# Decay products of a chunked linear attention by levels of multiplies instead of scans

## The diff under test

`prod` is no longer made by four scans (one per pair of heads) but in 7 levels over all pairs at once. At level l, in every group of 2·2^l positions, the right half is multiplied by the last value of the left half; each level works on half of the 512 columns, and level 0 also copies the even columns. Levels 0 to 3 stay in the slot of "product" and levels 4 to 6 move to the next slot, "product_end". `inv` is now the reciprocal of every fourth column of `prod` and three multiplies with alpha of 128 columns each, instead of one reciprocal column per pair and four scans of 127. Unit 2 (in `FIRST_PLAN`) has its product on GpSimd, in a space of its own; `FIRST_PLAN` is reordered. The `zeros` buffer and its memset go.

```diff
-BLOCK_STAGES = {0: "product", 2: "inverse", 3: "scores", 4: "mix", 5: "turn"}
+BLOCK_STAGES = {0: "product", 1: "product_end", 2: "inverse", 3: "scores", 4: "mix", 5: "turn"}
-FIRST_PLAN = [("product", 0), ("inverse", 0), ("product", 1),
-              ("scores", 0), ("inverse", 1), ("mix", 0), ("product", 2), ("inverse", 2), ("scores", 1), ("turn", 0),
+FIRST_PLAN = [("product", 0), ("product_end", 0), ("inverse", 0), ("product", 2), ("product_end", 2), ("product", 1),
+              ("scores", 0), ("product_end", 1), ("inverse", 1), ("mix", 0), ("inverse", 2), ("scores", 1), ("turn", 0),
               ("mix", 1), ("scores", 2), ("turn", 1), ("mix", 2), ("turn", 2)]
+BY_POOL = 2
...
-        def decay(eng, turn, u):
-            al = qka_of(u)[0:ROWS, 2]
...
-            for h in range(PAIRS):
-                eng.tensor_tensor_scan(prod[0:ROWS, h], al[:, h], zeros[0:ROWS], 1.0, ALU.mult, ALU.add).then_inc(product_done, 1)
...
+        def product_stages(eng, turn, u, levels):
...
+            for level in levels:
+                half = 1 << level
+                x, y = (t.rearrange("p h t -> p (h t)").rearrange("p (n two s) -> p n two s", two=2, s=half)
+                        for t in (out if level else qka_of(u)[0:ROWS, 2], out))
+                count = product_of(u, level)[1]
+                if level == 0:
+                    eng.tensor_copy(y[:, :, 0], x[:, :, 0]).then_inc(first, 1)
+                else:
+                    eng.wait_ge(done, at(turn, LEVELS * UPT, count))
+                if level == 1:
+                    eng.wait_ge(first, at(turn, UPT, count // LEVELS + 1))
+                left = x[:, :, 0, half - 1:half].to_broadcast(x[:, :, 1].shape)
+                eng.tensor_tensor(y[:, :, 1], x[:, :, 1], left, ALU.mult).then_inc(done, 1)
...
                 for stage, j in plan:
                     u = first_unit + j
+                    if stage == "product" and u == BY_POOL:
+                        product_stages(pool, turn, u, range(0, LEVELS))
                     if stage == "inverse":
                         scale_q(turn, u)
...
-                nc.vector.reciprocal(inv[0:ROWS, :, CHUNK - 1], prod[0:ROWS, :, CHUNK - 1]).then_inc(inv_begun, 1)
-                dve.wait_ge(inv_begun, at(turn, UPT, u + 1))
-                for h in range(PAIRS):
-                    nc.vector.tensor_tensor_scan(inv[0:ROWS, h, CHUNK - 2::-1], al[:, h, CHUNK - 1:0:-1],
-                                                 zeros[0:ROWS, 0:CHUNK - 1], inv[0:ROWS, h, CHUNK - 1:CHUNK],
-                                                 ALU.mult, ALU.add).then_inc(inv_done, 1)
...
+                pr, al, iv = (x.rearrange("p h (n four) -> p (h n) four", four=4)
+                              for x in (prod_of(u)[0:ROWS], qka_of(u)[0:ROWS, 2], inv[0:ROWS]))
+                nc.vector.reciprocal(iv[:, :, 3], pr[:, :, 3]).then_inc(inv_done, 1)
+                for i in (2, 1, 0):
+                    dve.wait_ge(inv_done, at(turn, 4 * UPT, 4 * u + 3 - i))
+                    nc.vector.tensor_tensor(iv[:, :, i], iv[:, :, i + 1], al[:, :, i + 1], ALU.mult).then_inc(inv_done, 1)
...
-                    if stage == "product":
-                        decay(dve, turn, u)
+                    if stage == "product" and u != BY_POOL:
+                        product_stages(dve, turn, u, range(0, 4))
+                    if stage == "product_end" and u != BY_POOL:
+                        product_stages(dve, turn, u, range(4, LEVELS))
...
-            nc.vector.memset(zeros[:], 0.0).then_inc(zeros_set, 1)
```

More of the change, by code:

```diff
@@ L50 @@
 AHEAD = 2
+LEVELS = CHUNK.bit_length() - 1
 SECOND = BLOCKS * FT
-BLOCK_STAGES = {0: "product", 2: "inverse", 3: "scores", 4: "mix", 5: "turn"}
+BLOCK_STAGES = {0: "product", 1: "product_end", 2: "inverse", 3: "scores", 4: "mix", 5: "turn"}
 BLOCK_PLAN = [[(BLOCK_STAGES[f - 4 * j], j) for j in range(UPB) if f - 4 * j in BLOCK_STAGES] for f in range(FT)]
-FIRST_PLAN = [("product", 0), ("inverse", 0), ("product", 1),
-              ("scores", 0), ("inverse", 1), ("mix", 0), ("product", 2), ("inverse", 2), ("scores", 1), ("turn", 0),
+FIRST_PLAN = [("product", 0), ("product_end", 0), ("inverse", 0), ("product", 2), ("product_end", 2), ("product", 1),
+              ("scores", 0), ("product_end", 1), ("inverse", 1), ("mix", 0), ("inverse", 2), ("scores", 1), ("turn", 0),
               ("mix", 1), ("scores", 2), ("turn", 1), ("mix", 2), ("turn", 2)]
+BY_POOL = 2
 SPARE = 2
@@ L102, in build_program @@
         ident = sb("ident", [P, P])
-        zeros = sb("zeros", [P, CHUNK])
         h_ps = [ctx.enter_context(nc.psum_tensor(f"h_ps{i}", [P, 512], F32)) for i in range(2)]
@@ L125, in build_program @@
         product_done = sem("product_done")
-        zeros_set = sem("zeros_set")
-        inv_begun = sem("inv_begun")
+        first_done = sem("first_done")
+        pool_product_done = sem("pool_product_done")
+        pool_first_done = sem("pool_first_done")
         last_kept = sem("last_kept")
@@ L163, in v_of, with prod_of @@
             return spare[:, 3 * PAIRS * CHUNK:3 * PAIRS * CHUNK + D_MODEL] if u == SPARE else v_sb[:, u % 2]
+        def prod_of(u):
+            if u != BY_POOL:
+                return prod
+            return y_all[:, BLOCKS - 3].rearrange("p m t -> p (m t)")[:, 0:PAIRS * CHUNK].rearrange(
+                "p (h t) -> p h t", h=PAIRS)
         def scores_bank(u, e):
@@ L175, in out_bank, with product_of @@
             return y_ps[2] if u in (1, 2) else t_ps
-        def decay(eng, turn, u):
-            al = qka_of(u)[0:ROWS, 2]
[L179 to L185, removed]
-            for h in range(PAIRS):
-                eng.tensor_tensor_scan(prod[0:ROWS, h], al[:, h], zeros[0:ROWS], 1.0, ALU.mult, ALU.add).then_inc(product_done, 1)
+        def product_of(u, levels):
+            if u == BY_POOL:
+                return pool_product_done, levels
+            return product_done, LEVELS * (u - (u > BY_POOL)) + levels
+        def product_stages(eng, turn, u, levels):
+            done, first = (pool_product_done, pool_first_done) if u == BY_POOL else (product_done, first_done)
+            out = prod_of(u)[0:ROWS]
+            if levels[0] == 0:
+                if u == 0:
+                    eng.wait_ge(alpha_loaded, 32)
+                else:
+                    eng.wait_ge(loaded_of(u), at(turn, 48 * UPB, loads_of(u)))
+                if u != BY_POOL:
+                    ge(eng, q_scaled, turn, UPT, u)
+                    ge(eng, k_scaled, turn, UPT, u)
+                    ge(eng, last_kept, turn, UPT, u)
+            for level in levels:
[5 more added lines that the diff above has]
+                    eng.tensor_copy(y[:, :, 0], x[:, :, 0]).then_inc(first, 1)
+                else:
+                    eng.wait_ge(done, at(turn, LEVELS * UPT, count))
[3 more added lines that the diff above has]
+                eng.tensor_tensor(y[:, :, 1], x[:, :, 1], left, ALU.mult).then_inc(done, 1)
         def loaded_of(u):
@@ L308, in scale_q @@
                 pool.wait_ge(loaded_of(u), at(turn, 48 * UPB, loads_of(u)))
-                pool.wait_ge(product_done, at(turn, PAIRS * UPT, PAIRS * (u + 1)))
+                done, count = product_of(u, LEVELS)
+                pool.wait_ge(done, at(turn, LEVELS * UPT, count))
                 q = qka_of(u)[0:ROWS, 0]
-                nc.gpsimd.tensor_tensor(q, q, prod[0:ROWS], ALU.mult).then_inc(q_scaled, 1)
+                nc.gpsimd.tensor_tensor(q, q, prod_of(u)[0:ROWS], ALU.mult).then_inc(q_scaled, 1)
             def hidden_lo(turn, s):
@@ L472, in inverse @@
             def inverse(turn, u):
-                al = qka_of(u)[0:ROWS, 2]
-                dve.wait_ge(product_done, at(turn, PAIRS * UPT, PAIRS * (u + 1)))
+                done, count = product_of(u, LEVELS)
+                dve.wait_ge(done, at(turn, LEVELS * UPT, count))
                 if u > 1:
                     ge(dve, state_done, turn, 2 * STATES, 2 * states_before(u - 1))
-                nc.vector.tensor_copy(p_last[0:ROWS, u % 2], prod[0:ROWS, :, CHUNK - 1]).then_inc(last_kept, 1)
-                nc.vector.reciprocal(inv[0:ROWS, :, CHUNK - 1], prod[0:ROWS, :, CHUNK - 1]).then_inc(inv_begun, 1)
-                dve.wait_ge(inv_begun, at(turn, UPT, u + 1))
-                for h in range(PAIRS):
-                    nc.vector.tensor_tensor_scan(inv[0:ROWS, h, CHUNK - 2::-1], al[:, h, CHUNK - 1:0:-1],
-                                                 zeros[0:ROWS, 0:CHUNK - 1], inv[0:ROWS, h, CHUNK - 1:CHUNK],
-                                                 ALU.mult, ALU.add).then_inc(inv_done, 1)
-                dve.wait_ge(inv_done, at(turn, PAIRS * UPT, PAIRS * (u + 1)))
+                nc.vector.tensor_copy(p_last[0:ROWS, u % 2], prod_of(u)[0:ROWS, :, CHUNK - 1]).then_inc(last_kept, 1)
+                pr, al, iv = (x.rearrange("p h (n four) -> p (h n) four", four=4)
[4 more added lines that the diff above has]
```

(3 more changed lines are left out.)

## The program it belongs to

```python
for t in range(S):
    state = alpha[:, :, t, :, None] * state + np.einsum('bhd,bhe->bhde', k[:, :, t], v[:, :, t])
    y[:, :, t] = np.einsum('bhd,bhde->bhe', q[:, :, t], state)
...
h = x @ w_in                                        # 384 -> 2048
g = np.maximum(h, 0.0) + alpha * np.minimum(h, 0.0)  # layer 1
g = np.where(h >= 1, h, np.where(h <= -1, 0.0, (h + 1) ** 2 / 4))  # layer 2
x = g @ w_out                                       # 2048 -> 384
```

## Where the time went without the edit

| | |
|---|---|
| time, median of 3 runs | 1010.08 us (1006.04 to 1011.81) |
| profiled execution: its own time, and its span | 1010.08 us, 1008.4 us |
| PE (TensorE matmul) busy | 960.4 us, 95% |
| DVE (VectorE) busy | 475.2 us, 47% |
| POOL (GpSimd) busy | 360.2 us, 36% |
| ACT (ScalarE) busy | 317.2 us, 31% |
| scans for `inv` (L482), 92 of 112x127 on `qka_sb` | 75.9 us, mean 883 ns |
| mean granted TensorE clock | 0.983 of full speed |

### Profiler output for the unedited kernel

One profiled execution on the slowest core, in us unless ns is written; L12 is line 12 of the kernel. 1 busy time (PEld: TensorE's weight loads), 2 busy tenths in 40 slices (PEclk: granted clock), 3 DMA queues, 4 the chain that ended last, 5 costly groups with the idle time before them and its releaser, 6 DMA issues.

```text
span 1008.4 us, 16798 instructions
## 1 busy us (share of the span) xinstructions
PE 960.4 (95%) x5970; PEld 944.0 (94%) x5970; DVE 475.2 (47%) x845; ACT 317.2 (31%) x673; POOL 360.2 (36%) x346
## 2 busy tenths in 40 slices
PE   8988899999989999899999999999999999999998
PEld 8888898988989999899999999999999999999998
DVE  8567456365365554445554344333333333333332
ACT  1333232322222322222322554232323232333322
POOL 3244323232322322322323685433333333434332
PEclk9889999999999999989999999999999999999999
DMA  5423303111111111111120140000000000000000
GB/s 141 115 74 98 75 1 63 33 32 33 33 32 33 32 32 33 33 33 32 32 79 1 63 128 15 1 25 1 24 1 23 0 23 0 23 0 23 0 25 24
DMA packets 14923, 37.02 MB, mean 37 GB/s; under 512 B 2224, under 2 KB 8368, under 8 KB 14864
## 3 DMA queue, kind: packets, MB, share of 16 engines
q1 hardware_dynamic: 14864, 36.19, 14.9%
HBM read 31.47 MB, written 4.72 MB: 36 GB/s over the span
## 4 chain that ended last, share of the span: by engine, by line
PE 83%; DVE 9%; issue 4%; ACT 1%; DVEq 0%; POOL 0%; POOLq 0%
PE h_ps L689 13%; PE h_ps L691 12%; PE h_ps L690 12%; PE y_ps L689 11%; PE y_ps L690 11%; PE y_ps L691 11%; DVE inv L482 5%; PE a_ps L654 4%; PE a_ps L630 2%; DVE qka_sb L488 2%; PE a_ps L650 2%; PE t_ps L640 1%; PE t_ps L624 1%; ACT g L399 1%; DVE p_last L478 1%
## 5 line engine op out<-in xcount | busy, mean ns | idle before, releaser
L318 POOL TENSOR_TENSOR g_lo<-g,g_hi 128x384 fp32r<-128x384 f32 x256 | 263.6, 1030 | 621.4 <-ACT g_hi L405 529.4
L399 ACT ACTIVATE g<-h_ps 128x384 f32<-128x384 f32 x256 | 126.0, 492 | 489.2 <-PE h_ps L691 489.2
L689 PE MATMUL h_ps<-x_lo,w_hi 128*128 128x384 f32 x768 | 266.7, 347 | 2.6 <-issue 2.6
L691 PE MATMUL h_ps<-x_hi,w_lo 128*128 128x384 f32 x768 | 260.2, 339 | 0.0
L690 PE MATMUL h_ps<-x_hi,w_hi 128*128 128x384 f32 x768 | 260.2, 339 | 0.0
L689 PE MATMUL y_ps<-g_lo,w_hi 128*128 128x384 f32 x768 | 257.5, 335 | 1.4 <-POOL g_lo L318 1.4
L691 PE MATMUL y_ps<-g_hi,w_lo 128*128 128x384 f32 x768 | 257.1, 335 | 0.0
L690 PE MATMUL y_ps<-g_hi,w_hi 128*128 128x384 f32 x768 | 257.0, 335 | 0.0
L542 DVE SCALAR_TENSOR_TENSOR g<-g 128x384 f32<-128x384 f32 x128 | 71.4, 558 | 244.9 <-ACT g L399 244.9
L689 PEld LDWEIGHTS h_ps<-x_lo,w_hi 128*128 128x128 f32 x768 | 146.8, 191 | 6.3 <-issue 4.0
L534 DVE SCALAR_TENSOR_TENSOR g<-g,slopes,h_ps 128x384 f32<-128x384 f32 x128 | 78.3, 612 | 148.0 <-ACT g L399 147.5
(11 more groups left out here) (79 smaller groups left out, 643.9 us busy)
## 6 DMA issues: line engine op xcount, KB each, us to landing
qka_sb<-qka SPq DMA_DIRECT2D x44, 288.0 KB, 4.7
w_raw<-w SPq DMA_DIRECT2D x32, 384.0 KB, 3.1
y<-y_all SPq DMA_DIRECT2D x24, 192.0 KB, 1.9
v_sb<-v SPq DMA_DIRECT2D x23, 192.0 KB, 4.9
y_all<-qka SPq DMA_DIRECT2D x2, 288.0 KB, 8.0
qka_sb<-qka SPq DMA_DIRECT2D x2, 192.0 KB, 3.4
qka_sb<-qka SPq DMA_DIRECT2D x2, 96.0 KB, 2.3
y_all<-v SPq DMA_DIRECT2D x1, 192.0 KB, 8.6
```

What stands on the lines that cost most here:

```text
L318: nc.gpsimd.tensor_tensor(g_lo[:, r], g32[:, r], g_hi[:, r].bitcast(F32), ALU.subtract).then_inc(g_lo_done, 1)
L399: nc.scalar.activation(g32[:, s % G_RING], h_ps[s % 2][:, 0:TOK], ACT.Relu, scale=-1.0 if s < SECOND else 0.5, bias=0.0 if s < SECOND else ...
L689: nc.tensor.matmul(out_, wh, lo, start=start, stop=False)
L691: last = nc.tensor.matmul(out_, wl, hi, start=False, stop=stop)
```

## On the chip

The edit cost 2.9% of the run time.

The changed kernel takes 1041.17 us (median of 4 runs, 1036.35 to 1043.89) against 1010.94 us: a ratio of 1.029 (95% interval 1.025 to 1.034), so it is 2.9% slower. The profiled execution took longer than any timed one: 1046.5 us of span against 1008.4 us before, at a mean granted clock of 0.957 against 0.983, where the seven timed executions have spans of 1034.6 to 1042.2 us at clocks of 0.962 to 0.970.

What follows compares the result with a forecast made beforehand. TensorE, busy 95% of the span, was taken to wait sizeably only for the scaled k, set by VectorE's inverse stage. 14 us gained less about 4 us before the first block leaves 10 us: 1000 us, range 984 to 1016.

Steps and rivals of the forecast that it cites:

- the delay: Units after a block's first: the longer product on VectorE starts the inverse 0.8 us later, netting 14 x 0.4 us gained.
- the gain of the inverse: Inverse stage on VectorE: reciprocal and three multiplies replace four scans, bringing the scaled k 1.2 us earlier per unit.
- the new stage alone: VectorE's inverse stage without GpSimd's hindrance: about 2.1 us, with 0.3 us estimated for 128 columns.
- the sum: Over the units: 7 x 1.2 + 14 x 0.4 = 14 us gained, before about 4 us of cost.
- the wait of 35.7 us: TensorE before the transposes: waiting for the scaled k, about 1.6 us for each of some 21 units.
- The way named as the strongest to the other side: Levels meet GpSimd's residuals, inverse 2 us late in 14 units, prologue loses 5 us: 8 us slower; slower had chance 0.20.
- a block's first unit has idle time for the longer product: Product slots on VectorE: idle time there for a block's first unit, but not for the other two.
- The price of that way, 1018 us: Whole kernel: 14 x 0.8 + 5 - 7 x 1.2 makes it 8 us slower, 1018 us.
- The cost ahead of the first block: Prologue: seven levels in series for unit 0 and a GpSimd product ahead of the second q scaling, about 4 us.

## Afterwards

### Why the prediction was wrong

The forecast was 1000 us (984 to 1016), with a chance of 0.60 for faster; the kernel took 1041 us, 3% slower and above the range. What bounds the kernel was read rightly: TensorE waits for the scaled k, and that moves with VectorE.

**The main cause.** The product by seven levels is more work for VectorE than four scans (4.78 us from start to start against 1.41 us in one unit), and it stands in front of the activation that the inverse follows. VectorE's slack there was 1.53 us (by how much the start-to-start times of the two instructions behind the product exceeded their back-to-back ones of 0.53 and 0.46 us). 4.78 less 1.41 less 1.53 is 1.84 us, which is the whole growth from state update to inverse (6.00 to 7.84 us). With the product put back to scans and the changed inverse kept, the kernel took 1007.3 us beside 1010.6 us before; with the inverse put back and the levels kept, 1044.6 us; with levels 4 to 6 left out, 1007.5 us; with the order of the first three units put back, 1041.3 us. On a chip where the kernel before took 1004.3 us, all seven levels in one slot took 1031.6 us, and a copy in place of the reciprocal, which takes 0.68 us of VectorE's work out of the inverse, 1038.3 us. The product decides. The late k costs twice: in the profiled executions TensorE waits 15.8 us longer for it, and the matmuls take 20.1 us longer at a lower granted clock.

**The step that failed, first: the delay.** I put the delay of the inverse by the longer product at 0.8 us in each of 14 units. It was 1.78 us in 9 of the 18 units after the first block and 0.2 us or less in the others; the nine late units wait 2.4 us each for k instead of 1.2 to 1.6 us. I had the own time of the levels nearly right (about 3.2 us predicted; 0.42 us for a level of 256 columns, and 0.45 us from one to the next), but not what meeting GpSimd adds. In the unit at 160 us no GpSimd work fell on the levels: three took 1.34 us and the last three 1.33 us. In the unit at 236 us they took 2.13 and 2.03 us, while GpSimd's residuals ran at 237.20 (1.01 us) and 240.65 us (1.07 us). Those 1.49 us are most of the 1.84. That share is read from the trace; no run took the residuals away.

**Second: the gain of the inverse.** I expected the new inverse to bring k 1.2 us earlier in every unit. It came hardly earlier: with the new inverse and the old product the k waits are 34.2 us in all, against 35.7 us. I took about 2.1 us for the new stage alone; it takes 3.0 us where GpSimd is idle (59.64 to 62.63 us, in the first block), since the reciprocal of 128 columns takes 0.94 us and not 0.3 us, and three dependent multiplies 1.22 us and not 0.9 us. But the estimate of the size matters less than the neighbour: an inverse that starts in time (3.6 us before TensorE is out of other work) lasts 4.8 to 5.1 us with scans, 4.8 us with multiplies, and even with the reciprocal replaced by a copy of 0.27 us. GpSimd's residual, q product and next residual fill that stretch, and VectorE's instructions wait or stretch between them. A wait of 1.2 to 1.6 us was there in every variant whose inverse starts in time.

**Third: the first block was not in the sum.** I took the wait of 35.7 us as 1.6 us for each of 21 units, but it was 3.9 to 4.0 us in the three units of the first block and 1.2 to 1.6 us in the others. Unit for unit, the first block also lost most. There both engines make `w_lo` (the residual of the weights) as well, and GpSimd runs several instructions back to back. The new kernel's VectorE and then GpSimd in the first of the three units:

```profile
53.22 2.76 DVE L218 TENSOR_TENSOR prod<-prod 112x256 f32<-112x256 f32 x3
55.90 0.60 DVE L568 SCALAR_TENSOR_TENSOR g<-g,slopes,h_ps 128x384 f32<-128x384 f32 x1
56.42 3.29 DVE L503 TENSOR_TENSOR w_lo<-w_raw,w_hi 128x384 fp32r<-128x384 f32 x1
59.64 0.15 DVE L512 COPY p_last<-prod 112x4 f32<-112x4 f32 x1
```

```profile
56.12 1.28 POOL L343 TENSOR_TENSOR qka_sb<-qka_sb,prod 112x512 f32<-112x512 f32 x1 [0.43 <-DVE prod L218]
57.36 0.99 POOL L350 TENSOR_TENSOR g_lo<-g,g_hi 128x384 fp32r<-128x384 f32 x1
58.31 0.99 POOL L335 TENSOR_TENSOR w_lo<-w_raw,w_hi 128x384 fp32r<-128x384 f32 x1
```

The product takes 7.50 us from start to start here (4.82 us for its first part and 2.68 us for its second, the first line above) where the scans took 3.58 us. And the split (the subtraction that makes `w_lo`) at 56.42 us takes 3.29 us, where one alone takes 0.55 us: it ends 0.4 us behind the last of GpSimd's three instructions (59.30 us). The late product pushed it into them: with all seven levels in one slot the split took 1.22 us, and the three k waits were 4.1 us each. In the changed kernel they grew from 3.9, 3.9 and 4.0 us to 6.0, 6.2 and 6.3 us, 6.7 us together; the 18 units behind the first block make the other 9.2 us of the 15.8 us (the nine late ones 10.0 us more, the nine others 0.8 us less).

**Fourth: the clock.** I left it out, and in the profiled executions it is the largest term; in the timed ones, whose clock stood at 0.962 to 0.970 and not at 0.957, it is about 12 us, an estimate (30.2 us between the medians, less 18.0 us of added waits in the profile). The granted clock around the late unit whose transposes start at 246.64 us (windows of the span; the figure behind the engines' busy times is the clock's share of full speed):

```profile
225.00:229.00 4.00, 4.00 (x27) 3.86 (x27) 1.29 (x2) 0.54 (x1) 0.00 (x0) 0.67 0.00 0
247.00:250.00 3.00, 3.00 (x21) 2.50 (x20) 0.57 (x2) 0.55 (x1) 0.00 (x0) 0.50 0.00 0
250.00:254.00 4.00, 4.00 (x15) 4.00 (x14) 1.44 (x3) 0.90 (x2) 0.00 (x0) 0.54 0.00 0
```

TensorE idles 2.38 us, and behind that its clock stands at 0.50, the 1.2 GHz level, for nearly 7 us. That costs about 3 us: from these transposes to the next unit's 23.70 us pass, where between the last two late units of the run, with the same wait and a clock of 1.00 behind it, it is 20.58 us. The clock fell behind seven of the nine late waits of 2.4 us and held behind two. It doesn't follow the length of one wait alone: it also fell (0.67 in the first row) after a wait of 1.28 us at 224 us in the changed kernel, and in the kernel before it fell behind 4 of the 18 waits of 1.23 to 1.57 us (0.66 from 394 to 398 us, after a wait of 1.23 us) and held behind the others.

Over the profiled executions the k waits and the matmuls' busy time were:

| kernel | k waits, us | matmuls busy, us |
|---|---|---|
| before | 35.7 | 960.4 |
| product by scans | 34.2 | 963.6 |
| only four levels | 35.1 | 961.1 |
| all levels in one slot | 41.8 | 974.1 |
| copy for the reciprocal | 48.3 | 972.6 |
| first units in the old order | 52.3 | 972.8 |
| the change | 51.5 | 980.5 |
| inverse by scans | 53.0 | 978.4 |

So 12 to 20 us of clock come with 6 to 17 us of added wait, but not in proportion. These are single executions, and the granted clock of one kernel varies between executions (0.962 to 0.970 in the seven timed ones of the changed kernel). What decides whether the clock falls behind a given wait stays open.

**What held.** The way named as the strongest to the other side, levels meeting GpSimd's residuals and the inverse starting 2 us late, is what happened, in 9 units and not in 14. That a block's first unit has idle time for the longer product was right too: all six behind the first block stay 3.59 us ahead. The price of that way, 1018 us, still took off the 1.2 us gain of the first units, and had neither the first block nor the clock. The cost ahead of the first block was put at about 4 us; the fourth unit's transposes come 5.7 us later (62.7 against 57.0 us), 2.1 us of that in their own k wait, which leaves 3.6 us. So that term was right in size; a level on GpSimd takes 0.68 us (median), near the 0.75 us assumed.

**Two rules beside the trace.** The Trainium skill, "SBUF — State Buffer", section "Who interferes with whom", says that a VectorE instruction with two SBUF inputs and a GpSimd instruction that reads SBUF contend, and that the one that issues second blocks. The 3.29 us of the split agree in kind: both of its inputs are in SBUF, and it was held behind three GpSimd instructions in a row. The Trainium skill, "Vector Engine (DVE) Microarchitecture Reference", section 5.2, says that a port is slower where its elements don't come in adjacent pairs. The trace agrees for the multiplies of every fourth column: 394 ns (median) for 128 columns, hardly less than the 426 ns of a level with 256. It doesn't agree for the first level, whose elements lie at a step of two, not in adjacent pairs either: 418 ns for its 256 columns, no slower than the higher levels. There the measurement decides.

### What to carry to other kernels

When an operation is exchanged for a cheaper one on the critical stage and a dearer one elsewhere on the same engine, count the slack between the last outside release (here the state update) and the critical stage's start; what exceeds it is delay one for one (1.84 us here). Count the work at its length beside the other engine's, not alone: the same six levels took 2.67 us alone and 4.16 us beside GpSimd. Where two engines hold each other up, the length of a stage is set by the neighbour's work in it, and cutting one's own instructions there may bring nothing. Price a longer TensorE wait with the clock that may follow it: here the clock took 20.1 us beside 18.0 us of waits in the profile, and with all levels in one slot 13.7 us beside 6.2 us of added k wait.

### What the runs showed of the hardware that I had not expected

A reciprocal of 112x128 float32 on VectorE takes 946 ns (941 to 951) and one of 112x4 takes 174 ns, so 6.2 ns for each further column, where a copy of the same 128 strided columns takes 272 ns. A multiply of 128 columns at a step of four elements takes 394 ns, nearly as much as 256 columns (418 ns at a step of two elements, 426 ns for the higher levels). A VectorE instruction can be held up through a whole run of GpSimd instructions that follow each other without a gap: 3.29 us for a subtraction that takes 0.55 us alone, read from the trace. TensorE's clock can fall to its lower level behind a wait of 1.23 us in one place and hold behind one of 2.38 us in another.
